# The gates of a mixture-of-experts stage in an array and a gather of their own

**Profile.** The page is one execution under the profiler, slowest core; times in us unless marked ns, Lnnn a source line. Parts: engine busy times, 40 slices in busy tenths (PEclk is TensorE's granted clock), DMA queues, the critical chain, the costliest instruction groups (busy, mean ns, idle before and its releaser), DMA issues.

```text
span 836.8 us, 18599 instructions
## 1 busy us (share of the span) xinstructions
PE 823.3 (98%) x6533; PEld 707.0 (84%) x6533; DVE 477.9 (57%) x1469; ACT 395.8 (47%) x1057; POOL 241.5 (29%) x261
## 2 busy tenths in 40 slices
PE   7999999999999999999999999999999999999996
PEld 6888888888888888888888888888888888888885
DVE  7765575665766656756565578776543445554000
ACT  5674555545455455554554337533434334343442
POOL 5992000000000000000000101386665656666432
PEclk9999999999999999999999999999999999999999
DMA  8764211102112111121100026575555444552100
GB/s 243 226 190 152 77 52 58 33 15 76 52 41 69 33 40 51 52 76 35 32 13 2 27 88 168 167 224 176 165 161 169 128 140 140 164 157 66 50 14 11
DMA packets 54427, 80.18 MB, mean 96 GB/s; under 512 B 11752, under 2 KB 28136, under 8 KB 54210
## 3 DMA queue, kind: packets, MB, share of 16 engines
q1 hardware_dynamic: 47986, 67.57, 26.6%
q0 software_dynamic: 4000, 11.29, 4.2%
q10 hardware_dynamic: 2352, 0.14, 0.3%
HBM read 69.51 MB, written 11.30 MB: 97 GB/s over the span
## 4 chain that ended last, share of the span: by engine, by line
PE 94%; DMA 2%; DVE 2%; issue 0%; ACT 0%; SPq 0%; POOL 0%; POOLq 0%; ACTq 0%; DVEq 0%
PE ps_h L852 24%; PE ps_y L869 22%; PE ps_h L1004 16%; PE ps_s L1033 15%; PE ps_out L797 4%; PE ps_s L755 3%; PE ps_y L1028 3%; PE ps_out L1033 1%; PE ps_out L956 1%; DMA y_scratch<-gate_tok 1%; PE ps_s L774 1%; DMA arena<-in_k 1%; PE ps_s L780 1%; PE ps_s L777 1%; DMA en_all<-y_scratch,gather_ids 0%
## 5 line engine op out<-in xcount | busy, mean ns | idle before, releaser
L852 PE MATMUL ps_h<-x_hi,win_hi 128*128 128x256 f32 x576 | 165.6, 295 | 0.1
L852 PE MATMUL ps_h<-x_lo,win_hi 128*128 128x256 f32 x576 | 158.5, 283 | 0.0
L852 PE MATMUL ps_h<-x_hi,win_lo 128*128 128x256 f32 x576 | 158.3, 283 | 0.0
L1160 ACT CAST gated_hi<-gated 128x256 fp32r<-128x256 f32 x144 | 58.5, 406 | 138.3 <-PE ps_y L869 98.4
L1428 DVE TENSOR_TENSOR gated_lo<-gated,gated_hi 128x256 fp32r<-128x256 f32 x144 | 64.6, 449 | 101.9 <-ACT gated_hi L1160 101.9
L852 PEld LDWEIGHTS ps_h<-x_hi,win_hi 128*128 128x128 f32 x576 | 107.8, 190 | 8.3 <-issue 2.7
L869 PE MATMUL ps_y<-wout_hi,gated_hi 128*128 128x512 f32 x288 | 114.1, 396 | 0.0
L869 PE MATMUL ps_y<-wout_hi,gated_lo 128*128 128x512 f32 x288 | 113.8, 395 | 0.0
L628 POOL MEMSET arena<- 128x64 bf16 x2 | 0.2, 151 | 390.8 <-DVE x_lo L1402 390.8
L869 PE MATMUL ps_y<-wout_lo,gated_hi 128*128 128x512 f32 x288 | 112.1, 389 | 0.0
L852 PEld LDWEIGHTS ps_h<-x_hi,win_lo 128*128 128x128 f32 x576 | 107.9, 191 | 2.3
(11 more groups left out here) (241 smaller groups left out, 1563.7 us busy)
## 6 DMA issues: line engine op xcount, KB each, us to landing
arena<-in_moe_w SPq DMA_DIRECT2D x64, 512.0 KB, 4.2
arena<-in_v SPq DMA_DIRECT2D x40, 128.0 KB, 3.2
y_scratch<-y_sb SPq DMA_DIRECT2D x9, 512.0 KB, 3.8
en_all<-in_moe_w_in SPq DMA_DIRECT2D x16, 256.0 KB, 3.9
arena<-in_v SPq DMA_DIRECT2D x16, 256.0 KB, 3.2
en_all<-in_moe_w_out SPq DMA_DIRECT2D x16, 256.0 KB, 3.9
arena<-in_q SPq DMA_DIRECT2D x31, 128.0 KB, 2.4
arena<-in_k SPq DMA_DIRECT2D x31, 128.0 KB, 2.9
```

Source lines behind the costliest of these rows:

```text
L852: last = pe.matmul(ps_h[m % 2][:, 0:TB], a[:, c, w], r[:, c, x], start=n == 0, stop=n == 3 * KC - 1)
L1160: act.copy(gh[m % 2][:], gate[:]).then_inc(act_gh, 1)
```

**Starting point.**

| what | before |
|---|---|
| time, median of 3 runs | 843.28 us (843.1, 843.28, 1354.14) |
| span of the profiled execution | 836.8 us |
| TensorE busy | 823.3 us (98%) |
| VectorE, ScalarE, GpSimd busy | 477.9, 395.8, 241.5 us |
| TensorE busy between 547 and 830 us | 283.00 of 283.00 us |
| GpSimd busy between 547 and 830 us | 165.41 of 283.00 us |
| granted TensorE clock, 484 to 830 us | 1.00 |
| DMA engines' mean busy share, 547 to 830 us | 0.41 |

**Computes.**

```python
x = _moe_ref(x=attn, w_in=w_in, w_out=w_out)          # [2304, 512]
xn = x / (norm(x) + 1e-6);  en = emb / (norm(emb) + 1e-6)
logits = xn @ en.T / tau
expert_idx = argmax(logits, axis=1)
probs = exp(logits - max) / (sum(exp(logits - max)) + 1e-9)
gate_w = probs[arange(N), expert_idx]
for e in range(8):
    mask = expert_idx == e
    h = maximum(x[mask] @ w1[e], 0.0)                 # [., 1024]
    out[mask] = gate_w[mask, None] * (h @ w2[e])      # [., 512]
```

**Change tried.** The gates get a DRAM array of their own, `gate_scratch`, so rows of `y_scratch` have 512 words instead of 513. Each of the 25 tiles has a second indirect gather, of one word per token, straight into its column of `gates`; ScalarE's copy of the gate column is gone, and ScalarE waits for that gather before it scales the rows. The two stores of gates have a semaphore each. The row gathers of the first two tiles are issued before GpSimd waits for the first gates' store; their gate gathers come behind it. A row gather may start once the tile that had its buffer is transposed on TensorE, where it waited for ScalarE's eviction of it. The zero row of the new array is stored beside that of the old one. The fifth tile's gather is issued ahead of the first scatter.

```diff
-    y_dram = nc.dram_tensor("y_scratch", (TOK + 1, DM + 1), F32, kind="Internal").ap()
+    y_dram = nc.dram_tensor("y_scratch", (TOK + 1, DM), F32, kind="Internal").ap()
+    gate_dram = nc.dram_tensor("gate_scratch", (TOK + 1, 1), F32, kind="Internal").ap()
...
         def store_gates(eng, t0, t1):
-            eng.dma_start(y_dram[1 + t0 * P:1 + t1 * P, DM:DM + 1].rearrange("(t p) a -> p (t a)", p=P),
-                          gate_tok[:, t0:t1], allow_slow_non_contiguous=True).then_inc(st_gate, 16)
+            eng.dma_start(gate_dram[1 + t0 * P:1 + t1 * P, :].rearrange("(t p) a -> p (t a)", p=P),
+                          gate_tok[:, t0:t1], allow_slow_non_contiguous=True).then_inc(st_gate[t0 > 0], 16)
...
                     sp.dma_start(y_dram[0:1, :], zero_row).then_inc(st_zero, 16)
+                    sp.dma_start(gate_dram[0:1, :], zero_row[:, 0:1]).then_inc(st_zero, 16)
...
                 if t >= 2:
 
-                    pool.wait_ge(act_x, t - 1)
+                    pool.wait_ge(pe_x, t - 1)
                     pool.wait_ge(ld_x[s], 16 * (t // 2))
+                    pool.wait_ge(ld_gate[s], 16 * (t // 2))
...
+            def fetch_gate(t):
+                s = t % 2
+                n = EARLY_TILES * P if t < AHEAD else TOK
+                pool.indirect_dma_start(gates[:, t:t + 1], None, gate_dram[0:1 + n, :],
+                                        bass.IndirectOffsetOnAxis(ap=gather_ids[:, s:s + 1], axis=0),
+                                        bounds_check=n, oob_is_err=False).then_inc(ld_gate[s], 16)
...
-            pool.wait_ge(st_zero, 16)
+            pool.wait_ge(st_zero, 32)
             pool.wait_ge(st_y, 16 * (NBLK - 1))
-            pool.wait_ge(st_gate, 16)
             fetch(0)
             fetch(1)
             split_x(0)
+            pool.wait_ge(st_gate[0], 16)
+            fetch_gate(0)
+            fetch_gate(1)
             split_x(1)
             split_h(0)
 
             pool.wait_ge(dve_tab, 1)
             pool.wait_ge(dve_ids, 1)
             pool.wait_ge(st_y, 16 * NBLK)
-            pool.wait_ge(st_gate, 32)
+            pool.wait_ge(st_gate[1], 16)
             fetch(2)
             split_h(1)
             fetch(3)
             pool.wait_ge(dve_sc, 3)
             split_x(2)
+            fetch_gate(2)
+            fetch(4)
             put(0)
-            fetch(4)
+            fetch_gate(3)
+            fetch_gate(4)
             for t in range(AHEAD, ST):
                 if t + 1 < ST:
                     split_x(t + 1)
                 if t + 3 < ST:
                     fetch(t + 3)
+                    fetch_gate(t + 3)
                 split_h(t)
                 put(t - 1)
...
             def take_xT(t):
                 act.wait_ge(pe_x, t + 1)
                 act.copy(xeh, ps_x[:]).then_inc(act_xh2, 1)
-                act.copy(gates[:, t:t + 1], x[t % 2][:, DM:W])
                 act.copy(xr, ps_x[:]).then_inc(act_x, 1)
...
                 if t >= 2:
                     act.wait_ge(st_out[t % 2], 16 * (t // 2))
+                act.wait_ge(ld_gate[t % 2], 16 * (t // 2 + 1))
                 act.activation(out_rows[t % 2], rows_in(t)[:], ACT.Copy, scale=gates[:, t:t + 1]).then_inc(act_y, 1)
```

More of the change, by code:

```diff
@@ L52, in reach, with _program @@
         eng.wait_ge(sem, count)
-def _program(nc, q, k, v, w_in, w_out, emb, tau, w1, w2, y_dram, en_dram, out):
+def _program(nc, q, k, v, w_in, w_out, emb, tau, w1, w2, y_dram, gate_dram, en_dram, out):
     B, H, D, S = q.shape
@@ L98, in _program @@
     PAD = 8
-    W = DM + 1
     NC, RAWS = 4, 5
@@ L286, in _program @@
         emb_rows, emb_sq = en[0:E, 3, :], en[0:E, 2, :]
-        zero_row = y[0:1, :, :].rearrange("p a n -> p (a n)")[:, 0:W]
+        zero_row = y[0:1, 0, :]
         w_raw = [en[:, (4 + i) % E, :] for i in range(WR)]
         flat = en[:].rearrange("p e d -> p (e d)")
-        x = [flat[:, i * W:(i + 1) * W] for i in range(2)]
-        xr, hid, hr = flat[:, 2 * W:2 * W + DM], flat[:, 2 * W + DM:2 * W + DM + FE], flat[:, 2 * W + DM + FE:2 * W + DM + 2 * FE]
-        ids, scatter_f, scatter_ids_all = (flat[:, 2 * W + DM + 2 * FE + i * COLS:2 * W + DM + 2 * FE + (i + 1) * COLS]
+        x = [flat[:, i * DM:(i + 1) * DM] for i in range(2)]
+        xr, hid, hr = flat[:, 2 * DM:3 * DM], flat[:, 3 * DM:3 * DM + FE], flat[:, 3 * DM + FE:3 * DM + 2 * FE]
+        ids, scatter_f, scatter_ids_all = (flat[:, 3 * DM + 2 * FE + i * COLS:3 * DM + 2 * FE + (i + 1) * COLS]
                                            for i in range(3))
@@ L373, in _program @@
             "dve_first_expert", "dve_order", "dve_numbers", "dve_upto", "dve_first_ids", "dve_logit_less_top"))
-        dve_den, dve_gate, st_gate = sem("dve_gate_den"), sem("dve_gate"), sem("st_gate")
+        dve_den, dve_gate, st_gate = sem("dve_gate_den"), sem("dve_gate"), [sem(f"st_gate{i}") for i in range(2)]
         dve_cnt, dve_nt, pe_end, dve_past, pe_table = (sem(n) for n in (
@@ L382, in _program @@
         ld_x = [sem(f"ld_x{i}") for i in range(2)]
+        ld_gate = [sem(f"ld_gate{i}") for i in range(2)]
         pe_x, act_xh2, act_x, pool_x = sem("pe_xT"), sem("act_xT_hi"), sem("act_xT"), sem("pool_xT_lo")
@@ L477, in store_y @@
                     sp.wait_ge(e, blk + 1)
-                sp.dma_start(y_dram[1 + blk * TB:1 + (blk + 1) * TB, 0:DM].rearrange("(t p) d -> p t d", p=P),
+                sp.dma_start(y_dram[1 + blk * TB:1 + (blk + 1) * TB, :].rearrange("(t p) d -> p t d", p=P),
                              y[:]).then_inc(st_y, 16)
@@ L1189, in evict @@
                 if blk == 1:
-                    act.wait_ge(st_zero, 16)
+                    act.wait_ge(st_zero, 32)
                 act.copy(y[:, 0, :], ps_y[0][:]).then_inc(ev_y[0], 1)
@@ L1479, in evict @@
                 if blk == 1:
-                    dve.wait_ge(st_zero, 16)
+                    dve.wait_ge(st_zero, 32)
                 dve.tensor_copy(y[:, 1, :], ps_y[1][:]).then_inc(ev_y[1], 1)
@@ L1775, in attention_mlp_experts @@
     E = w1.shape[0]
-    y_dram = nc.dram_tensor("y_scratch", (TOK + 1, DM + 1), F32, kind="Internal").ap()
+    y_dram = nc.dram_tensor("y_scratch", (TOK + 1, DM), F32, kind="Internal").ap()
+    gate_dram = nc.dram_tensor("gate_scratch", (TOK + 1, 1), F32, kind="Internal").ap()
     en_dram = nc.dram_tensor("en_scratch", (E, DM), F32, kind="Internal").ap()
-    _program(nc, q, k, v, moe_w_in, moe_w_out, expert_emb, tau, w1, w2, y_dram, en_dram, out)
+    _program(nc, q, k, v, moe_w_in, moe_w_out, expert_emb, tau, w1, w2, y_dram, gate_dram, en_dram, out)
 _INS = ['q', 'k', 'v', 'moe_w_in', 'moe_w_out', 'moe2_expert_emb', 'moe2_tau', 'moe2_w1', 'moe2_w2']
```

**Predicted.** TensorE was taken to bound the kernel, busy for 823.3 of 836.8 us. Only its 0.57 us wait for the first gather was to go: 843.28 - 0.57 = 842.7 us, between 842.0 and 843.8.

**Outcome.** Run time went up by 1.4%.

The changed kernel took 854.5 us (median of 6) where the kernel before took 843.48 us beside it: ratio 1.0138, interval 1.011 to 1.0166, which is 11.6 us slower by the ratio and 11.0 us by the medians. The ratio goes by the fast executions alone, so the one of 1354 us before the change isn't in it. A later session gave 856.9 against 842.8 us, ratio 1.0164 (1.013 to 1.0197). In the profiled execution the span is 851.0 us and its time 852.75 us; the profile of before has a span of 836.8 us. Wherever both are on record for one execution, the time is 1.7 to 1.8 us above the span. So the profile of before belongs to an execution of some 838.6 us (an estimate from that difference), faster than the 843.28 us beside which it was set; the 6.5 us between those two are mostly a difference between executions.

What follows compares the result with a forecast made beforehand.

Steps and rivals of the forecast that it cites:

- the gates' store and gather overlap with the weights' loads: At the first tiles: this overlap was given no cost, as the first rows are scaled only some 30 us later.
- The wait for the first rows would vanish: At the first tile: gather starts 4 to 5 us earlier, lands near 513, so TensorE's 0.57 us wait goes.
- GpSimd's period: Per tile of 12.3 us on TensorE: second gather takes about 1 us of GpSimd's 2.0 us idle, about 1 left.
- the rival: Second gather costs GpSimd 2.3 us, period 12.6 passes TensorE's by 0.3 us; near 849 us, held unlikely without a number.
- The gates' landing isn't waited for: In each tile: gates are gathered three tiles before ScalarE scales with them, so nothing waits for their landing.

Runs made afterwards that it cites:

- late gathers: The changed kernel with the first two tiles' row gathers waiting for the first gates' store again: ratio 1.0183 to the kernel before, later 858.1 us, ratio 1.0178.

**Why the prediction was wrong.**

- **Main cause.** The forecast was 842.7 us against 843.28, a small gain, with a range of 842.0 to 843.8; measured were 854.5 us, a ratio of 1.0138, about 11.6 us slower. That the kernel would stay within 2%, to which the prediction gave 98%, came true, but the direction was wrong. Moving the gates from a column of rows 2052 bytes apart to a packed array made their store a run of 4-byte writes to adjacent addresses. The store of the last 256 gates then took 10.5 us to land instead of 1.6 us, held up the weights (9.9 instead of 3.8 us) and delayed the third tile's row gather, for which TensorE then waited 8.94 us. Shown twice: adding just such a store to the kernel before, read by nobody, cost 1.21% (the same store to words 2052 bytes apart 0.12%, interval -0.04 to 0.28%); and giving each gate 64 bytes in the changed kernel brought the store back to 1.6 us and removed that wait, though half of the loss stayed for another reason, told below.
- **The step that failed.** The prediction said that the gates' store and gather overlap with the weights' loads and that the first rows are scaled only 30 us later, and so put their cost at nothing. It priced no store in the new layout; the only one that it timed was the first, at the old layout's 10.34 us. It left out the second store, issued at 535 us before the change, whose landing GpSimd awaits before it gathers the third tile's rows, and what stands behind a store on the transfer engines. Its 1.6 us was not a property of 1 KB: with such a store of the same 256 words added to the kernel before at 4, 8, 32 and 2052 bytes' distance, it landed in 9.3, 4.4, 1.7 and 1.9 us. The change edited that distance in the same diff line that gave the gates an array of their own.
- **Where the 14.2 us between the profiled spans lie.** TensorE waited 8.94 + 0.20 + 1.47 + 1.42 = 12.0 us where it had waited 0.57 us for rows, so 11.5 us more; and after the long wait it ran 4.70 us at a granted clock of 0.50, which is 2.35 us lost by the clock. (The same instructions took 4.72 us here and 2.55 us at full clock in the version with gates 64 bytes apart, 2.2 us less.) Together 13.6 to 13.8 us; some 0.5 us isn't accounted for.
- **The wait for the first rows would vanish.** It fell from 0.57 to 0.20 us only. The gather started 3.1 us earlier, not the forecast 4 to 5, and took 6.59 instead of 3.65 us, so it landed at 517.31 instead of 517.43 us. It was issued while the first gates' store was still under way; with gates 64 bytes apart the early gather took 4.7 us and TensorE had no wait for it, so some 1.9 us of the delay go with the packed store. Behind it TensorE now waited 1.47 us at the first expert's product, because ScalarE waited 1.49 us for weights and the rows' high part stood behind them. With late gathers this wait was gone, and with early gathers and gates 64 bytes apart it was 0.2 us: it needed both the early gathers and the packed store. "Starts earlier by 4 us" was taken for "lands earlier by 4 us" without asking what else was in flight.
- **GpSimd's period.** The prediction reckoned about 1 us for the second gather and 2.0 us of idleness to take it from, and held the rival (GpSimd slower than TensorE in every tile, 849 us) for unlikely. The verdict was right, with less to spare than thought: the second gather takes 1.0 to 1.7 us with 0.3 us of issue ahead of it, and GpSimd's busy time from 650 to 700 us grew from 30.83 to 37.29 us, which is 1.6 us in each tile of 12.3 us. Still TensorE is busy for 50.00 of 50.00 us there, and a version with all 25 extra gathers ran as fast as the kernel before.
- **The gates' landing isn't waited for.** True for ScalarE, but the prediction overlooked another waiter: the fifth tile's row gather shares a slot of ids with the third tile's gate gather and waited 3.45 us for it to land, and the low part of the next rows stood behind that on GpSimd. This gave 1.42 us of TensorE's waits in the changed kernel. With the gates 64 bytes apart and nothing else it grew to 5.78 us: counted from the third tile's rows, TensorE, now at full clock, arrived 2.2 us sooner, and GpSimd had the low part 2.2 us later. That is why this edit alone left a ratio of 1.0069. Four slots of ids, with rows gathered ahead of gates, removed it.
- **The best version isn't a gain.** With gates 64 bytes apart, four slots of ids and the new order the kernel took 838.75 against 839.28 us, ratio 0.9995 (0.9986 to 1.0004). There was 0.57 us to win from the start, as the prediction said, and another wait of 0.7 us takes its place.

**What to carry to other kernels.**

When a change moves data to another layout, don't carry the old transfer's duration over: ask how far apart its small writes are, who waits for each store, and what is issued behind it. In this case single words written one by one did well from 32 bytes' distance on (256 words), or as pieces of 512 bytes, and a packed array of words was the worst place. More distance isn't always better: 2048 words landed in about half the time at 64 bytes as at 2052. Where two indirect gathers share their ids, the next gather that needs that slot waits for both to land, so give ids more slots (four were enough here).

**What the runs showed of the hardware.**

- A store of 256 words of 4 bytes took 9.3 to 11.2 us to land where the words were adjacent, 4.4 us at 8 bytes' distance, 1.7 us at 32, 1.6 to 1.7 at 64 and 1.6 to 1.9 at 2052. The Trainium skill, page "DMA: Bandwidth & Descriptors", section "Specifications", has it that transfers below 512 B make the engine read, modify and write. That alone doesn't separate these runs: all these pieces are 4 bytes long, and from 32 bytes' distance on they land in under 2 us. That each write must wait for the one before it to the same small unit of memory is my reading of it; no run looks inside.
- A store of 2048 such words took 10.8 to 12.3 us packed, 5.4 to 6.1 us at 64 bytes' distance and 10.0 to 10.4 us at 2052.
- The packed store of 256 words holds up what is issued behind it. Loads of 512 KB went from 3.8 to 9.7 us (medians), the unchanged store behind it from 1.6 to 10.6 us, and a gather on another engine's queue took 12.75 us. Meanwhile the transfer engines count as busy (0.48 of the time) at 17 GB/s: busy share without bandwidth is the sign to look for in a table of windows.
- A wait of 9 us cost TensorE 2.2 to 2.35 us more in clock: the granted clock was 0.50 for the 4.70 us that followed it.
